# Extra transposes of the identity matrix on TensorE in the first steps of an attention and feed-forward kernel

## The edit

Four groups of fp32 transposes of the identity by itself are added to TensorE's program: 9 behind the wait for the identity and ahead of `scores(0)`; 16 between `times_v(0)` and `times_v(1)` in step 2; 6 at the end of step 0, behind `scores(2)` and ahead of `transpose_p(1)`; 10 at the end of step 3, behind `scores(5)` and ahead of `times_v(3)`. They write to bank 7, and nothing reads what they write. No semaphore, wait or DMA is added or moved.

```diff
+FILL, FILL_STEP = (9, 16), {0: 6, 3: 10}
...
+            def keep_going(count):
+
+                for _ in range(count):
+                    nc.tensor.transpose(bank(x_bank(0, 0), 128), ident[:, :], ident[:, :])
+
             pe.wait_ge(ident_ok, 1)
+            keep_going(FILL[0])
             scores(0)
             scores(1)
             for v in range(NU):
                 n, k = divmod(v, UNITS)
                 for w in summed_at(v):
                     times_v(w)
+                    if w == 0:
+                        keep_going(FILL[1])
                 transpose_p(v)
...
                 if v + 2 < NU:
                     scores(v + 2)
+                if v in FILL_STEP:
+                    keep_going(FILL_STEP[v])
```

## The computation

```
# 1 attention: a band of |i-j| < 16, and 24 block summaries (max of K, mean of V over 32 tokens)
scores_l = where(|i-j| < 16, q @ k.T / 8, -1e9)
scores_s = q @ kmax.T / 8 + log(32)
x = softmax([scores_l, scores_s]) @ [v, vmean]            # [2, 768, 512]
# 2 token mixing of rank 32, then a channel layer
u = x + ((x.T @ U) @ V).T
x = u + relu(u @ w_ch1) @ w_ch2                           # 512 -> 2048 -> 512
# 3 gated layer on tokens mixed with the one before
xk = mu_k*x + (1-mu_k)*prev(x);  xr = mu_r*x + (1-mu_r)*prev(x)
out = sigmoid(xr @ w_r) * (relu(xk @ w_k)**2 @ w_v)
```

## Baseline

| | us |
|---|---|
| median of 3 runs | 525.37 |
| lowest and highest of them | 519.86, 525.53 |
| the profiled execution, whole | 523.51 |
| its span, first to last instruction | 521.7 |
| TensorE busy in the span | 502.5 |
| TensorE busy from 60 to 520 us (460 us) | 457.8 |

### One profiled run, no edit

One profiled execution on the slowest core, in us unless ns is written; L12 is line 12 of the kernel. 1 busy time (PEld: TensorE's weight loads), 2 busy tenths in 40 slices (PEclk: granted clock), 3 DMA queues, 4 the chain that ended last, 5 costly groups with the idle time before them and its releaser, 6 DMA issues.

```text
span 521.7 us, 8506 instructions
## 1 busy us (share of the span) xinstructions
PE 502.5 (96%) x3400; PEld 466.1 (89%) x3400; DVE 260.8 (50%) x621; ACT 202.1 (39%) x401; POOL 39.3 (8%) x55
## 2 busy tenths in 40 slices
PE   4688999999999999999999999999999999999997
PEld 3466999999999999999999999999889989988985
DVE  4675556365454434455354453685643553552501
ACT  5464534253253135242240431555643552561410
POOL 4464220110100000000000000000000000000000
PEclk9789999999999999999999999999999999999999
DMA  8995334121121110224142231400010001001001
GB/s 279 351 274 192 96 113 151 37 82 43 40 81 42 42 54 27 82 80 128 46 140 91 80 122 40 163 1 0 2 40 21 0 22 40 1 0 62 0 1 60
DMA packets 12872, 40.83 MB, mean 78 GB/s; under 512 B 1696, under 2 KB 1824, under 8 KB 12832
## 3 DMA queue, kind: packets, MB, share of 16 engines
q1 hardware_dynamic: 12400, 39.50, 23.2%
q10 hardware_dynamic: 432, 0.79, 0.4%
HBM read 37.13 MB, written 3.15 MB: 77 GB/s over the span
## 4 chain that ended last, share of the span: by engine, by line
PE 91%; DVE 3%; DMA 2%; issue 2%; ACT 1%; POOL 1%; SPq 0%; DVEq 0%; ACTq 0%; POOLq 0%
PE ps L686 88%; DMA vwin<-in_vw 2%; PE ps L738 2%; PE ps L689 1%; DVE P L526 1%; DVE u_lo L650 1%; ACT xa L467 1%; DVE xa L644 1%; DVE u_lo L569 0%; POOL vwin L335 0%; POOL kwin L304 0%; ACT m_hi L447 0%; DVE xnat L561 0%; DVE vsum L516 0%; SPq L191 0%
## 5 line engine op out<-in xcount | busy, mean ns | idle before, releaser
L686 PE MATMUL ps<-u_hi,w_hi 128*128 128x384 f32 x256 | 87.5, 342 | 0.0
L686 PE MATMUL ps<-h_hi,w_hi 128*128 128x384 f32 x256 | 87.2, 341 | 0.0
L686 PE MATMUL ps<-u_hi,w_lo 128*128 128x384 f32 x256 | 86.0, 336 | 0.0
L686 PE MATMUL ps<-u_lo,w_hi 128*128 128x384 f32 x256 | 86.0, 336 | 0.0
L686 PE MATMUL ps<-h_hi,w_lo 128*128 128x384 f32 x256 | 86.0, 336 | 0.0
L686 PE MATMUL ps<-h_lo,w_hi 128*128 128x384 f32 x256 | 86.0, 336 | 0.0
L430 ACT ACTIVATE h_hi<-ps 128x384 fp32r<-128x384 f32 x64 | 31.4, 491 | 117.5 <-PE ps L686 117.4
L607 DVE SCALAR_TENSOR_TENSOR h_lo<-ps,h_hi 128x384 fp32r<-128x384 f32 x64 | 35.7, 557 | 66.2 <-ACT h_hi L430 65.9
L612 DVE TENSOR_TENSOR yT<-ps,yT 128x384 f32<-128x384 f32 x64 | 35.6, 556 | 53.7 <-PE ps L686 53.7
L686 PEld LDWEIGHTS ps<-u_hi,w_hi 128*128 128x128 f32 x256 | 48.1, 188 | 1.8 <-issue 1.5
L686 PEld LDWEIGHTS ps<-h_hi,w_hi 128*128 128x128 f32 x256 | 48.1, 188 | 1.5 <-issue 1.5
(11 more groups left out here) (85 smaller groups left out, 742.9 us busy)
## 6 DMA issues: line engine op xcount, KB each, us to landing
wraw<-in_w SPq DMA_DIRECT2D x42, 512.0 KB, 3.5
vwin<-in_vw SPq DMA_DIRECT2D x8, 580.5 KB, 7.7
kT<-in_kT SPq DMA_DIRECT2D x8, 400.0 KB, 7.2
vT<-in_vT SPq DMA_DIRECT2D x8, 384.0 KB, 8.3
out<-scratch SPq DMA_DIRECT2D x12, 256.0 KB, 2.0
qt<-in_qT SPq DMA_DIRECT2D x6, 384.0 KB, 10.0
qt<-in_qT ACTq DMA_DIRECT2D x1, 384.0 KB, 8.7
U<-in_U SPq DMA_DIRECT2D x1, 384.0 KB, 12.4
```

The lines of the kernel that those rows point to most:

```text
L686: return nc.tensor.matmul(o, lhsT, rhs, start=start, stop=stop)
```

## Measured

Faster: a run takes 0.59% less time than it did.

| | before | changed |
|---|---|---|
| median of 20 runs, us | 525.15 | 521.48 |
| lowest and highest | 519.86, 527.63 | 519.83, 523.89 |
| profiled execution | 523.51 | 522.03 |
| its span | 521.7 | 520.2 |
| mean granted clock | 0.990 | 0.997 |

The ratio is 0.9941 with a 95% interval of 0.9922 to 0.996: the changed kernel is faster by 2.1 to 4.1 us, far inside 2%, but clear of noise with this many runs. (The ratio is estimated over all the runs; the quotient of the two medians is 0.993.) The lowest runs are alike; the changed kernel has lost the slow end, from 524 to 528, where 15 of the 20 runs of before lie.

What follows compares the result with a forecast made beforehand. TensorE was taken to bound the kernel, busy 502.5 of 521.7 us, with only the attention start able to move. From the profiled execution, 523.51 - 0.62 - 1.52 = 521.4 us; range 519.3 to 525.4.

Steps and rivals of the forecast that it cites:

- The path and the ceiling: Attention start, 54 us: its gain moves the end one for one; half clock after three falls costs 3.68 us, the ceiling.
- The first fall: Half clock within 16.5 to 17.0 us, slowing sum of V and `scores(4)`; the 16 should remove it: -0.62 us.
- The second fall: Half clock from 23.52 to 27.12 us; the 10 leave 1.85 us idle; gain 0 to 1.52, taken as 1.52.
- The third fall: Half clock from 37.08 to 41.05 us, untouched by the additions; could go only by shift, 0 to 1.54, taken as 0.
- rival 2: All three falls go, the last by the shift of the waits at 35 and 37 us: 519.8 us, chance 0.15.
- The 9 and the 6 at 0: Groups ahead of `scores(0)` and behind `scores(2)`: hidden, no gain as the key load covers until 8.47 us.
- the case the text named: The 6 behind `scores(2)`, at half clock: 1.3 us in a wait of 1.12, 0.2 too long.
- Rival 3: Added transposes don't count for the clock, or not enough; hidden without effect: 523.5 to 525.4 us, chance 0.15.
- Rival 4: The 16 at half clock take 3.4 us in a 2.20 wait, pushing `times_v(1)` by 1.2: 524.7 or 526.6, chance 0.10.
- What the profile would show: Full clock 16.5 to 20 us, `times_v(1)` at 15.5, `times_v(3)` near 22.3, large matmuls some 2 us before 54.5.
- The size: Whole kernel: 521.4 us, reckoned from the profiled execution without adding the 1.86 us to the median; chance 0.40.

Runs made afterwards that it cites:

- before_a: The kernel before, run once more with no edit, one profiled execution; 524.73 us.
- e2_only10: Changed kernel with only the 10 transposes ahead of `times_v(3)` kept; 522.80 us against 524.80 for the kernel before, ratio 0.9968.
- e1_only16: Changed kernel with only the 16 transposes between `times_v(0)` and `times_v(1)` kept; 523.19 us against 524.80 for the kernel before, ratio 0.998.
- e3_start: Changed kernel with only the 9 ahead of `scores(0)` and the 6 behind `scores(2)` kept; 523.40 us against 524.80 for the kernel before, ratio 0.9971.
- e6_more: Changed kernel without the 9 and the 6, with 15 for the 10 and 14 added ahead of `times_v(10)`; 521.20 us, ratio 0.9928 to the kernel before.
- e5_plain: Changed kernel with plain fp32 identity matmuls (4, 6, 2, 4) in place of the transposes (9, 16, 6, 10); 522.34 us, ratio 0.9947 to the kernel before.
- after_again: The changed kernel again, no edit, 12 runs on another chip; 521.96 us, ratio 0.9952 to the kernel before; its profile is its slowest run, 525.40.
- e4_double16: Changed kernel with 32 in place of 16 transposes between `times_v(0)` and `times_v(1)`; 522.94 us, ratio 0.9971 to the kernel before.
- before_b: The kernel before, run another time with no edit, one profiled execution; 523.82 us.

## Afterwards

### Why the prediction came out right, point by point

- **The path and the ceiling.** Right: the start passes to the end one for one (466.9 to 467.5 us behind it), and the gain stays within 1%. The 3.68 us are the ceiling of one execution and not of the kernel, though. They count the three falls behind 16 us of that profile and leave out the half clock of the start, which ended at 9.9 there and at 22 in before_a.
- **The first fall, 0.62 us.** Right in size: 0.90 for 1.50, which is 0.60. The gain showed in the profile of the changed kernel only as 0.2 us lost at `times_v(3)`, since the start ran 0.8 us behind, 0.44 of it the key load.
- **The second fall, 1.52 us, taken as gone.** Right: 2.10 for 3.60, with 1.64 us of idle time left where the prediction had 1.85. e2_only10 shows it for its group alone, and e1_only16 the fall that comes without it.
- **The third fall, taken as 0.** Mis-sized in both directions: the shift took it away (2.42 for 3.97), and a new one came at 46.5, which costs 49.46 to 51.45 = 1.99 in before against 46.65 to 50.24 = 3.59 here, 1.60 us. The net is 0 in this execution, by chance. Over the runs the mixture is this: of 33 runs of the changed kernel 20 have one stretch left, as forecast, and their median is 521.55; 9 have none, which is rival 2, and their median is 520.11; 4 have two or more.
- **The 9 and the 6 at 0.** The 9 hardly hold `scores(0)` up: it begins at 5.88 to 5.95 in the six profiles with a group ahead of it and at 5.77 to 5.99 in the eight without. The 6 started at half clock, took 12.13 - 10.80 = 1.33 us and overran their wait by some 0.2: the case the text named. The step that failed is that full clock at the start gives nothing because the key load at 8.47 covers it. That cover ends at 8.5; before_a has half clock until 22 and is 1.5 us late at `times_v(3)`, and these groups alone gave 1.4 us of median (e3_start). What they give on top of the others is not shown: the medians of e1, e2 and e3 are 1.6, 2.0 and 1.4 us under before, 5.0 together, where all four groups give 3.7, and e6_more does without the start groups.
- **Rival 3, transposes don't count.** Refuted: in e2_only10 ten transposes took the fall behind them away without moving what stands ahead by more than 0.1 us, 29 of 33 runs of the changed kernel have at most one stretch of half clock where 12 of 85 of before have, and e5_plain with plain matmuls is no better. In after_again the clock rose over 3 us into a group of nothing but transposes. The section "Part 4: PE-mode transpose" of the Trainium skill's "TensorE: Matmul & The Clock Gate" says otherwise, that transposes don't count as busy in the same way and full clock doesn't engage for them. These runs differ from it, and the measurement decides.
- **Rival 4, the 16 at half clock.** It isn't a rival but a part of the distribution: one of three profiles of the changed kernel, where the 16 took 3.55 us and overran by 1.7 (1.2 was worked out, with a wait of 2.20 that is 1.82 at half clock).
- **What the profile would show.** Half came. The clock was full from 16.5 to 20, and the 16 ended ahead of `xnat`. But `times_v(1)` was to stay at 15.5 and began at 16.26; `times_v(3)` was to begin near 22.3 and began at 23.09; the step at 27.12 was to move to 25.0 and moved to 25.81; the large matmuls were to begin 2 us earlier and began 1.2 earlier. All of this is the 0.8 us that the start ran behind.
- **The size.** 521.4 was forecast, 521.48 measured. That they agree to 0.1 us is luck. Like with like, the profiled executions are 523.51 and 522.03, a gain of 1.5 us where the sum has 2.1. The gain median to median is 3.7 us and not the 2.1 of the sum: the profiled execution of before was a good one (523.51 against 525.15). The forecast was right because it was made against that execution and left out the 1.86 us. Its reason, that the clock makes the executions differ, holds in part. In the changed kernel, runs with one stretch of half clock more took 1.4 us more (520.43 us on average with none, 521.84 with one). In before it is not so simple: the runs with 0.990 are faster than those with 0.993. And the profiles show a second cause, the key load between 7.95 and 9.80 us.

### What to carry to other kernels

Where matmuls of one form have two lengths in a profile, lay the rows of the two levels side by side, count the stretch on the path at both, and add up: that is what keeping the clock can give in that execution, and the half clock of the start comes on top where it reaches the path. Work thrown into a wait must fit the wait at half clock too, and both ends move: one of these transposes takes 0.22 us and not 0.11, and the wait of 2.20 us was 1.75 to 1.85. If it doesn't fit, it lengthens the executions that were slow anyway. And a start that differs from run to run is judged by the distribution of many runs: one profile of each showed falls in other places each time. The mean granted clock of every run counts the recorded falls where only a few runs have a profile.

### What was not expected of the hardware

- The granted clock is recorded as full in the first microseconds of every profile, while the 16 score matmuls take 1.08 us there and 0.64 us later. Only the lengths show that the start is at half clock, until between 7.5 and 22 us.
- The place of a fall differs between executions of the same program: 16.8, 23.6, 37.3 us in one, 25.5 and 39.1 in the next, 16.5, 23.3, 47.2 in the third. The same wait of 1.68 us ahead of `times_v(10)` brought half clock in two profiles of the changed kernel and none in after_again.
- The fall at 37 us was gone in the changed kernel, e1_only16 and e2_only10, where the waits ahead of it stood as long as before and had only moved by 1.3 us earlier, 0.6 later and 1.5 earlier; in e4_double16, 0.9 earlier, it was there. It was gone in before_b with the waits 0.3 later and there in e3_start with them 0.4 later. So the length of the waits alone doesn't decide, and neither does a shift of a given size; what does is not shown here.
